# A chunked delta rule: squares, weights and one scaling leave VectorE, the base level is read from SBUF

### Which function is being tuned?

```python
k_n = k / (np.linalg.norm(k, axis=-1, keepdims=True) + 1e-06)
for t in range(S):
    y[:, :, t] = np.einsum('bhd,bhde->bhe', q[:, :, t], state)
    v_old = np.einsum('bhde,bhd->bhe', state, kt)
    state = state + bt[:, :, :, None] * np.einsum('bhd,bhe->bhde', kt, vt - v_old)
...
silu = g * (1.0 / (1.0 + np.exp(-g)))      # g = xn @ w_gate, val = xn @ w_val
return (silu * val @ w_out)
...
ye = np.maximum(x[mask] @ w1[e], 0.0) @ w2[e]
```

### What was edited?

In the heads:

- The base level no longer goes through TensorE (`base` is gone). `start` copies the pair elements of `nA` from SBUF into `T0`, whose diagonal was preset, and transposes that into `V[0]`; the first product of the levels waits for the transpose. `start` of half 0 stands ahead of the level-4 copies, half 1 behind them.
- From the third chunk on, GpSimd folds the squares from 48 to 12 per row in two additions, and VectorE sums 12 instead of 48.
- The last two coefficient products go from VectorE to GpSimd.
- The solved matrix is copied by ScalarE without scaling (`solution`); the coefficients multiply the right side `R` on GpSimd (`weigh`), and `chain_u` waits for that.
- Both parts of half 1's matrix come behind the third level's copies; the state of half 0 stands between the level-3 copies. The values of chunk n+1 are scaled one chunk later in GpSimd's order.
- The clearing of `US` goes from VectorE to GpSimd, and the filler matmuls (`keep_on`) of the heads are taken out.

In the MLP's first block the splits of parts 4 to 8 come one or two steps later (`SPLIT`), and ahead of the expert layer `keep_on(4)` becomes `keep_on(2)`.

```diff
-    cols = [j == i, -1.0 * (j < i), j > i]
-    for s in [1] + LEVELS:
+    cols = [j == i, -1.0 * (j < i), j > i, (i // 2 == j // 2) & (j < i)]
+    for s in LEVELS:
...
+    def coefs(eng, n, b):
+        eng.wait_ge(scale_step, 3 * n + 2)
+        eng.tensor_tensor(brinv[:], kinv[:], beta[:, b], ALU.mult).then_inc(scale_step, 1)
+        eng.wait_ge(scale_step, 3 * n + 3)
+        eng.tensor_tensor(coef[:, b], kinv[:], brinv[:], ALU.mult).then_inc(coef_done, 1)
...  gpsimd
             pool.tensor_tensor(ksq[:], kraw[:, b], kraw[:, b], ALU.mult).then_inc(ksq_done, 1)
+            if not I(n, 1):
+                for step in range(2):
+                    half = D >> step + 1
+                    pool.wait_ge(ksq_done, 3 * n - 1 + step)
+                    pool.tensor_tensor(ksq[:, :, 0:half], ksq[:, :, 0:half], ksq[:, :, half:2*half], ALU.add).then_inc(ksq_done, 1)
+        def weigh(m, b, h):
+            if h == 0: pool.wait_ge(lo_done[1], min(NCH, m + 2) * 2)
+            pool.wait_ge(r_done[h], m + 1)
+            pool.tensor_tensor(R[h][:], R[h][:], coef[:, b, units(h)].unsqueeze(2).to_broadcast([128, HP, D]), ALU.mult).then_inc(rs_done, 1)
...
         def body(n, b, rnd, par):
+            if not I(n, 1):
+                for h in range(2): weigh(n - 1, (b - 1) % NBUF, h)
+                if left(n, 1): values(n + 1, *at(b, rnd, 1))
             if left(n, 2): square(n + 2, *at(b, rnd, 2))
             if left(n, 1):
                 for h in range(2): low(n + 1, 1 - par, h)
             if left(n, 2):
+                pool.wait_ge(lo_done[1], n * 2 + 4)
+                coefs(pool, n + 2, at(b, rnd, 2)[0])
                 scales(n + 2, at(b, rnd, 2)[0])
-                values(n + 2, *at(b, rnd, 2))
...  scalar
+        def solution(m, h):
+            act.wait_ge(c_mm[h], m + 1)
+            act.wait_ge(u_mm[h], m)
+            act.activation(T1[h][:], pa[h], ACT.Copy).then_inc(t1_done[h], 1)
...  vector
         def start(n, h):
-            dve.wait_ge(b_mm[h], n + 1)
+            dve.wait_ge(a_done[h], n * 2 + 2)
             if I(n, 1): dve.wait_ge(v_preset, 2)
-            dve.copy_predicated(V[h][:, 0], mask(0), whole(h)).then_inc(v0_done[h], 1)
+            dve.copy_predicated(T0[h][:], mask(0), nA[h][:]).then_inc(v0_done[h], 1)
             dve.wait_ge(v0_done[h], n + 1)
-            dve.transpose(T0[h][:], V[h][:, 0]).then_inc(t0_done, 1)
+            dve.transpose(V[h][:, 0], T0[h][:]).then_inc(t0_done, 1)
...
-        def scaled(n, b, h):
-            dve.wait_ge(c_mm[h], n + 1)
-            dve.wait_ge(u_mm[h], n)
-            dve.tensor_tensor(T1[h][:], pa[h], coef[:, b, units(h)].unsqueeze(2).to_broadcast([128, HP, C]), ALU.mult).then_inc(t1_done[h], 1)
...
             for h in range(2):
                 turn(n, 1, h)
                 grow(n, 2, h)
-            if more: matrix(n + 1, nb, 1, 1)
-            if chain: state(m, bm, 0)
-            for h in range(2): grow(n, 3, h)
-            if chain: state(m, bm, 1)
+            for q in range(2):
+                if more: matrix(n + 1, nb, 1, q)
+                else: next(late)
+            for h in range(2):
+                grow(n, 3, h)
+                if chain: state(m, bm, h)
             if not more: next(late)
             if left(n, 2): square_sums(n + 2)
+            if more: start(n + 1, 0)
             for h in range(2): grow(n, 4, h)
-            if more:
-                for h in range(2): start(n + 1, h)
-            if left(n, 2): coefs(n + 2, at(b, rnd, 2)[0])
+            if more: start(n + 1, 1)
+            if left(n, 2): inverse(n + 2)
             for h in range(2): residue(n, h)
...  tensor
-        pe.wait_ge(hl_clear, 1)
-        keep_on(vps[:, 0], 12)
...
-            if h == 0: keep_on(vps[:, 1], 4)
...
-                    if m == h == 0: keep_on(chn[0], 8)
-                    if m == h == 0: keep_on(chn[1], 10)
...
-            if not chain: keep_on(chn[0], 6)
-            if more: base(n + 1, 1 - par, 0)
...  MLP, first block
+SPLIT = {0: 3, 2: 4, 4: 5, 5: 6, 6: 7, 7: 8}
-            if b == 0 and f + 3 < WPART - 1: weight_high(f + 3)
+            if b == 0 and f in SPLIT: weight_high(SPLIT[f])
...
-            if I(n, 1): keep_on(4)
+            if I(n, 1): keep_on(2)
```

More of the change, by code:

```diff
@@ L71, in mask @@
     def mask(l): return cst[:, (3+l)*C:(4+l)*C].bitcast(U32).unsqueeze(1).to_broadcast([128, HP, C])
-    eye16 = sb("eye16", [128, C], F16); nid16 = sb("nid16", [128, 128], F16)
+    nid16 = sb("nid16", [128, 128], F16)
     kvraw = place("kvraw", [128, NBUF, 2, NP, D], Map.XT); kraw = kvraw[:, :, 0]; vraw = kvraw[:, :, 1]; beta = sb("beta", [128, NBUF, NP])
@@ L97, in attention @@
     gp_mm = sem2("gp_mm"); bank_read = sem2("bank_read"); a_done = sem2("a_done"); cm_done = sem("cm_done"); hi_done = sem2("hi_done"); lo_done = sem2("lo_done")
-    b_mm = sem2("b_mm"); v0_done = sem2("v0_done"); t0_done = sem("t0_done"); turn_done = sem2("turn_done")
+    v0_done = sem2("v0_done"); t0_done = sem("t0_done"); turn_done = sem2("turn_done")
     p_mm = sem2("p_mm"); v_done = sem2("v_done"); tt_mm = sem2("tt_mm"); t_mm = sem2("t_mm"); tt_cp = sem2("tt_cp"); t_cp = sem2("t_cp")
     e_mm = sem2("e_mm"); e_cp = sem2("e_cp"); c_mm = sem2("c_mm"); t1_done = sem2("t1_done")
-    ks_mm = sem2("ks_mm"); r_done = sem2("r_done"); u_mm = sem2("u_mm"); u_cp = sem2("u_cp"); s_mm = sem2("s_mm"); s_done = sem2("s_done"); y_mm = sem2("y_mm");
+    ks_mm = sem2("ks_mm"); r_done = sem2("r_done"); rs_done = sem("rs_done"); u_mm = sem2("u_mm"); u_cp = sem2("u_cp"); s_mm = sem2("s_mm"); s_done = sem2("s_done"); y_mm = sem2("y_mm");
     y_out = sem2("y_out")
@@ L219, in low @@
                 elif h == 1: pool.wait_ge(lo_done[0], n * 2 + 2)
-                elif left(n, 1): pool.wait_ge(ksq_done, n + 2)
+                elif left(n, 1): pool.wait_ge(ksq_done, 3 * n + 4)
                 else: pool.wait_ge(vn_done, n + 1)
                 pool.tensor_tensor(HL[h][par][rows[g], 1, :, g], nA[h][rows[g]], HL[h][par][rows[g], 0, :, g], ALU.subtract).then_inc(lo_done[h], 1)
+        def weigh(m, b, h):
+            if h == 0: pool.wait_ge(lo_done[1], min(NCH, m + 2) * 2)
+            pool.wait_ge(r_done[h], m + 1)
+            pool.tensor_tensor(R[h][:], R[h][:], coef[:, b, units(h)].unsqueeze(2).to_broadcast([128, HP, D]), ALU.mult).then_inc(rs_done, 1)
         for h in range(2): clear(h, 0)
@@ L229, in gpsimd @@
         for h in range(2): low(0, 0, h)
+        pool.wait_ge(lo_done[1], 2)
+        coefs(pool, 1, 1)
         scales(1, 1)
+        for h in range(2):
+            pool.memset(US[h][:, 0], 0.0).then_inc(us_clear, 1)
         values(0, 0, 0)
         values(1, 1, 0)
+        for h in range(2):
+            pool.memset(US[h][:, 1:NBUF, 1], 0.0).then_inc(us_clear, 1)
         def body(n, b, rnd, par):
+            if not I(n, 1):
+                for h in range(2): weigh(n - 1, (b - 1) % NBUF, h)
+                if left(n, 1): values(n + 1, *at(b, rnd, 1))
             if left(n, 2): square(n + 2, *at(b, rnd, 2))
@@ L237, in body @@
             if left(n, 2):
+                pool.wait_ge(lo_done[1], n * 2 + 4)
+                coefs(pool, n + 2, at(b, rnd, 2)[0])
                 scales(n + 2, at(b, rnd, 2)[0])
-                values(n + 2, *at(b, rnd, 2))
         iterations(pool, body)
-        pool.wait_ge(lo_done[1], NCH * 2)
+        next(late)
+        for h in range(2): weigh(NCH - 1, (NCH - 1) % NBUF, h)
     def scalar(act, late):
@@ L271, in scalar @@
         act.wait_ge(const_in, 16)
-        for l in range(NL - 1):
+        for h in range(2): preset(T0[h][:])
+        for l in range(1, NL - 1):
             for h in range(2): preset(V[h][:, l])
@@ L278, in scalar @@
         for h in range(2): preset(V[h][:, NL])
+        root(1)
         for h in range(2): preset(E[h][:])
-        root(1)
+        act.wait_ge(masks_in, 16)
+        act.activation(nid16[:], ident, ACT.Copy, scale=-1.0).then_inc(const16, 1)
         def body(n, b, rnd, par):
@@ L283, in body @@
             chain = not I(n, 1); more = left(n, 1)
+            for h in range(2):
+                if chain: solution(m, h)
             for h in range(2): tt_copy(n, 0, h)
@@ L297, in body @@
                 tt_copy(n, 3, h); t_copy(n, 3, h)
+            if left(n, 2): root(n + 2)
             tt_copy(n, 4, 0); t_copy(n, 4, 0)
-            if left(n, 2): root(n + 2)
             tt_copy(n, 4, 1)
@@ L305, in scalar @@
         next(late)
+        for h in range(2): solution(NCH - 1, h)
         next(late)
@@ L315, in square_sums, with inverse @@
         def square_sums(n):
-            dve.wait_ge(ksq_done, n + 1)
-            dve.tensor_reduce(kss[:], ksq[:], AX.X, ALU.add).then_inc(kss_done, 1)
-        def coefs(n, b):
+            dve.wait_ge(ksq_done, 1 if I(n, 1) else 3 * n + 1)
+            dve.tensor_reduce(kss[:], ksq[:, :, 0:D if I(n, 1) else D // 4], AX.X, ALU.add).then_inc(kss_done, 1)
+        def inverse(n):
             dve.wait_ge(root_done, n + 1)
```

(68 more changed lines are left out.)

### What did one profiled run look like?

One profiled execution on the slowest core, in us unless ns is written; L12 is line 12 of the kernel. 1 busy time (PEld: TensorE's weight loads), 2 busy tenths in 40 slices (PEclk: granted clock), 3 DMA queues, 4 the chain that ended last, 5 costly groups with the idle time before them and its releaser, 6 DMA issues.

```text
span 1105.9 us, 29208 instructions
## 1 busy us (share of the span) xinstructions
PE 1055.1 (95%) x12666; PEld 935.1 (85%) x12666; DVE 621.5 (56%) x1144; ACT 406.0 (37%) x680; POOL 383.8 (35%) x322
## 2 busy tenths in 40 slices
PE   7899999999899999999999999999989999999996
PEld 5688888888788788888888888887979999999995
DVE  7899998999765525426235235253524455444521
ACT  5456655555544422222213213222322333323310
POOL 7334433432221321431422422324333444344521
PEclk8999999999899999999999999999989999999998
DMA  7233333343325103000100000000044452344100
GB/s 200 60 76 84 90 83 78 88 101 100 103 74 154 57 15 143 22 8 29 29 30 8 22 29 1 1 29 1 22 167 124 161 160 90 94 140 164 53 16 28
DMA packets 41832, 81.14 MB, mean 73 GB/s; under 512 B 9455, under 2 KB 29695, under 8 KB 41688
## 3 DMA queue, kind: packets, MB, share of 16 engines
q1 hardware_dynamic: 36840, 68.62, 21.0%
q0 software_dynamic: 4864, 10.65, 3.5%
HBM read 65.07 MB, written 15.58 MB: 73 GB/s over the span
## 4 chain that ended last, share of the span: by engine, by line
PE 78%; DVE 13%; issue 4%; DMA 2%; POOL 1%; ACT 1%; SPq 0%; DVEq 0%; POOLq 0%
PE gps L1124 12%; PE vps L1124 12%; PE ops L1226 12%; PE vps L1237 11%; PE ops L1140 11%; DVE V L349 3%; PE vps L435 2%; PE ops L525 2%; DVE KQ L337 2%; PE gps L449 2%; PE ops L1161 2%; PE vps L439 2%; DVE T L354 2%; PE ops L508 1%; PE ops L435 1%
## 5 line engine op out<-in xcount | busy, mean ns | idle before, releaser
L830 POOL TENSOR_TENSOR hl<-hf,hh 128x512 fp32r<-128x512 f32 x62 | 81.0, 1306 | 267.2 <-ACT hh L908 267.2
L1124 PE MATMUL gps<-XT,WG 128*128 128x512 f32 x648 | 162.7, 395 | 1.6 <-POOL XT L819 1.6
L1124 PE MATMUL vps<-XT,WG 128*128 128x512 f32 x648 | 158.9, 390 | 0.2 <-DVE xt L957 0.2
L1124 PEld LDWEIGHTS vps<-XT,WG 128*128 128x128 f32 x648 | 121.5, 188 | 25.8 <-DVE hf L1050 0.6
L1124 PEld LDWEIGHTS gps<-XT,WG 128*128 128x128 f32 x648 | 119.5, 188 | 24.9 <-POOL XT L819 1.7
L1046 DVE TENSOR_TENSOR gs<-gps,sig 128x512 f32<-128x512 f32 x72 | 49.7, 690 | 149.7 <-ACT sig L901 149.6
L258 ACT ACTIVATE Tt<-vps 128x512 f16<-128x512 f32 x120 | 71.4, 596 | 125.3 <-PE vps L435 122.5
L1105 DVE SCALAR_TENSOR_TENSOR h2l<-vps,h2h 128x480 fp32r<-128x480 f32 x64 | 42.0, 656 | 110.9 <-ACT h2h L940 110.9
L1140 PE MATMUL ops<-WO,hh 128*128 128x400 f32 x480 | 97.8, 345 | 2.2 <-POOL hl L830 2.2
L1140 PEld LDWEIGHTS ops<-WO,hh 128*128 128x128 f32 x480 | 87.9, 188 | 8.0 <-POOL hl L830 3.6
L940 ACT ACTIVATE h2h<-vps 128x480 fp32r<-128x480 f32 x64 | 36.4, 569 | 154.3 <-PE vps L1237 154.2
(11 more groups left out here) (184 smaller groups left out, 2061.8 us busy)
## 6 DMA issues: line engine op xcount, KB each, us to landing
raw<-in_w_experts SPq DMA_DIRECT2D x32, 768.0 KB, 6.9
kvraw<-in_k SPq DMA_DIRECT2D x24, 192.0 KB, 2.4
kvraw<-in_v SPq DMA_DIRECT2D x24, 192.0 KB, 2.5
x<-Y SPq DMA_DIRECT2D x48, 96.0 KB, 2.3
xr<-x SPq DMA_DIRECT2D x24, 192.0 KB, 2.4
KQ<-in_k_feat SPq DMA_DIRECT2D x22, 192.0 KB, 3.1
KQ<-in_q_feat SPq DMA_DIRECT2D x22, 192.0 KB, 3.6
x<-yo SPq DMA_DIRECT2D x5, 768.0 KB, 3.5
```

The costliest lines, as they stand in the source:

```text
L830: pool.tensor_tensor(low(n), hf[:, f % 2], high(n), ALU.subtract).then_inc(hl_done, 1)
L1124: mm = pe.matmul(out, WG[:, f // 4, 2 * lo + which, k*512+(f%4)*128:k*512+(f%4+1)*128], X[:, par, k], start=(k == 0 and i == 0), stop=(k = ...
```

### How long did it take before?

| | |
|---|---|
| median of 3 runs | 1112.48 us (1110.83 to 1115.85) |
| the profiled execution's own time | 1107.77 us |
| its span in the trace | 1105.9 us |
| busy share of the span: PE, DVE, ACT, POOL | 95%, 56%, 37%, 35% |
| heads | from the start to about 324 us |

### What did the forecast say?

VectorE and TensorE were taken to share the limit, busy 23.3 and 22.8 us of a 24.6 us chunk. 1112.5 - 16 (chunks) - 6 (start) - 1 (MLP) gave about 1089 us, range 1077 to 1102.

### What happened to the run time?

Faster: a run takes 1.0% less time than it did.

The changed kernel takes 1101.42 us in the median of 4 runs (1099.77 to 1103.28), against 1113.13 us (1110.83 to 1115.85) before: a ratio of 0.9898, with a 95% interval from 0.9868 to 0.9928. That is 11 to 12 us, about half of what was forecast. In the two later rounds of runs the kernel before had medians of 1109.18 us (25 runs) and 1107.54 us (10 runs), so kernels of different rounds are compared by their ratio to the kernel before of the same round, and not by their times.

What follows compares the result with a forecast made beforehand.

Steps and rivals of the forecast that it cites:

- the start: Beginning of the heads: clearings of US and filler matmuls leave the path, some of 8 us returns, 6 us counted.
- the MLP: MLP's first block, TensorE busy 23.3 of 25 us: the later splits may give 1 us.
- The step that failed: Chunks of the heads: work taken from VectorE saves 1.5 us per chunk, 16 us over 11 chunks.
- the sum of the rows: VectorE in one chunk: two scalings, most of the sum of squares and two small products go, 2.3 us by row means.
- The feared lengthening: Each chunk's right side, GpSimd weighting, TensorE chain grows over 1.5 us; with a lower-clock start about 1118 us; slower 0.05.

### Why was the prediction wrong?

The direction was right, and the sizes given to the start and to the MLP came out near the measured ones, the start's in part by luck; the size of the whole was not right. Forecast were 23 us (16 in the chunks, 6 at the start, 1 in the MLP), so about 1089 us; measured were 11.7 us by the medians, at the slow end of the stated range.

**The step that failed: 1.5 us saved per chunk, 16 us over 11 chunks.** A chunk in which TensorE makes no stop of its own takes 23.85 us in the trace of the kernel before and 23.55 us in that of the change (an undisturbed chunk, in what follows): 0.3 us saved, a fifth of the forecast. (Over ten chunks the one pair of traces differs by 5.5 us, but stops of TensorE that nothing in the profile explains add up to over 6 us in each of the two and fall in different chunks.) VectorE's work did fall, in such a chunk from 23.05 to 21.43 us, by 1.6 us where the sum of the rows had promised 2.3. The forecast judged both engines by a whole chunk, VectorE at 23.3 us and TensorE at 22.8 us of 24.6. It foresaw that the residue and the right side would wait for TensorE, and yet charged this with a third of the relief only; it was four fifths. The chunk has to be cut where the pace changes hands. The busy time of the kernel before, in one chunk: from the residue to the end of the first half's matrix, from there to the end of the state's update, and from there to the next residue.

```profile
core 0: us, PE busy (x) PEld busy (x) DVE busy (x) ACT busy (x) POOL busy (x), PEclk, DMA share, GB/s
119.08:126.15 7.07, 6.95 (x229) 6.42 (x226) 6.95 (x15) 1.25 (x3) 4.90 (x4) 1.00 0.58 130
126.15:137.37 11.22, 10.21 (x350) 9.11 (x349) 10.78 (x21) 8.75 (x17) 3.76 (x4) 1.00 0.25 67
137.37:142.92 5.55, 5.55 (x183) 4.87 (x176) 5.32 (x11) 4.11 (x9) 0.85 (x1) 1.00 0.26 70
```

The same three stretches of an undisturbed chunk of the changed kernel:

```profile
110.52:117.59 7.07, 7.02 (x233) 6.42 (x231) 6.03 (x12) 2.99 (x6) 6.28 (x7) 1.00 0.54 123
117.59:129.03 11.44, 10.53 (x358) 9.36 (x357) 10.94 (x22) 9.23 (x18) 6.28 (x7) 1.00 0.30 80
129.03:134.08 5.05, 4.27 (x139) 3.71 (x139) 4.46 (x10) 3.00 (x8) 0.67 (x3) 1.00 0.20 55
```

**The main cause of the measured outcome is that the work taken from VectorE lay in the first and the third of these stretches, and there TensorE was busy for 6.95 of 7.07 us and for 5.55 of 5.55 us already.** In the first, VectorE's work fell from 6.95 to 6.03 us and the stretch stayed at 7.1 us: the right sides and the residue now wait for TensorE. In the middle stretch, the only one in which TensorE has gaps (10.21 of 11.22 us busy, VectorE 10.78), the change takes nothing away; in its new order the same instructions keep VectorE busy for 10.94 us, and the stretch is 0.2 us longer; why was not separated. In the third 0.5 us were gained, where TensorE also lost one of its two runs of base products and is no longer full; VectorE waits 0.5 us there before the residue. So 0.5 us less 0.2 us is the 0.3 us of the chunk.

The chain of waits of the changed kernel shows the first stretch, here of the chunk after this one, as TensorE alone (start us, us, what):

```profile
134.26 0.47 PE vps L500 x16
134.72 0.89 PE ops L514 x26
...
135.84 0.34 PE vps L458 x8
136.18 0.89 PE ops L514 x26
...
137.31 0.34 PE vps L458 x8
137.65 0.64 PE gps L468 x9
```

In the kernel before, the chain went through VectorE here, with TensorE right beside it; a chain tells who came last, and not by how little.

Runs on the chip bear this out from four sides; all chunks here are undisturbed ones. With the solved matrix copied by VectorE again (1.36 us more of VectorE's instructions per chunk, in the first stretch) the chunk took 24.0 instead of 23.55 us, a third of what was added, and the whole 0.9912 of the time before, instead of 0.9898. With half of TensorE's products for the right side left out (about 1.1 us less TensorE work, in the same stretch) the chunk took 22.62 us and the whole 0.9815. With 0.86 us of VectorE's masked copies left out in the middle stretch, the chunk took 22.77 us. And the kernel before with the squares and coefficients alone moved to GpSimd, 0.86 us less of VectorE's busy time in the third stretch, took 0.9985 of its time, with an interval that holds 1: its third stretch became 0.42 us shorter and the first stretch behind it 0.42 us longer.

**What did gain.** Read from the pair of traces, 7.2 us up to the second residue, 0.3 us in each of the next nine chunks and 0.8 us behind the heads make about 10.6 us, an estimate that leaves out the last chunk, against 11.7 us measured. The start's part together with the base level, without any of VectorE's relief, took 0.9929 of the time before (interval 0.9887 to 0.9971), with an undisturbed chunk of 23.74 us; its interval overlaps the change's, and so the times can't share out the gain between the parts.

**The start: 6 us forecast, 6.2 us measured at the first residue and 7.2 us at the second.** The size was right, the source only in part, and so the agreement is partly luck. The forecast put it down to the clearings and the fillers, some 8 us on the path, of which 2 would come back; with these alone the first two residues came 2.4 and 3.7 us earlier. Part of what came back is in the early products: without the fillers 32 products of keys take 3.68 us, where 16 of them took 1.09 us right behind the fillers. The other half of the gain comes from other parts of the change; which of them was not separated.

**The MLP: 1 us forecast, 0.8 us measured** from the last residue to the end (783.0 and 782.2 us). That is within the spread of the traces: this stretch takes 783.0 to 784.9 us in the four kernels with the old MLP and 780.9 to 784.2 us in the four with the new one. The later splits close TensorE's gaps: in the first 89.3 us from the first product on it is busy 89.3 us instead of 86.9. Part of this is lost at the hand-over, where GpSimd weighs two right sides of 0.83 us before it makes the low half of x: from the start of the last residue's second half to the MLP's first product it is 8.4 us instead of 7.1.

**The feared lengthening did not come.** It would have come from GpSimd's weighting of the right side queueing behind its matrices. In the chunk of the chain above GpSimd stood idle for 0.16 and 0.56 us until VectorE's right sides came, and between 90 and 280 us the profile's list of waits names none of TensorE for GpSimd.

**Regimes within a chunk.** The Trainium skill bears on the failed step. The page "Perfetto Trace Analysis", section "Optimization Strategy", says that a kernel can have several regimes in which the most contended engine changes, and to look for gaps within one regime. This case agrees, on a scale of 5 to 11 us within each chunk, as the three stretches show.

**What stays open.** In the last chunk, where the MLP's first products mix with the heads, the profiled execution of the change ran TensorE at half its clock for long, and that of the kernel before did not. The busy time by stretch of the change there:

```profile
276.00:290.20 14.20, 12.46 (x375) 10.93 (x376) 8.26 (x14) 8.95 (x16) 4.04 (x3) 0.88 0.50 135
290.20:292.20 2.00, 0.05 (x3) 0.03 (x2) 1.14 (x2) 1.95 (x3) 1.05 (x1) 0.76 0.11 40
292.20:308.50 16.30, 16.30 (x195) 15.89 (x196) 9.23 (x21) 2.23 (x6) 3.43 (x1) 0.50 0.30 99
```

TensorE stood still for 2 us, with VectorE and ScalarE at work, and then ran 16.3 us at a granted clock of 0.50, the lower of its levels (1.2 of 2.4 GHz). The last chunk took 38.6 us there, 30.9 us in the kernel before and 33.4 to 37.4 us in the other six kernels traced. The kernel before with only the clearings and fillers of the start changed ran at 0.50 there too, from 295 to 310 us, so the long stretch at the lower clock does not need the parts that relieve VectorE. With one trace each, whether the change makes it more frequent can't be said. Open, too, is what stops TensorE where the profile names nothing.

### What carries over to other kernels?

Cut a pipelined period where the pace changes hands, and compare both engines stretch by stretch: relief of an engine that is busy for 95% of the period can be worth next to nothing in a stretch where its neighbour is at 98%. Work moved off an engine counts only in the stretch that this engine paces, so ask of every instruction that is moved in which stretch it stood. To find out which engine paces a stretch, leave out a known amount of one engine's work there and see whether the period follows, as it followed here: 0.93 us for 1.1 us of TensorE's work, 0.78 us for 0.86 us of VectorE's. Compare periods that nothing disturbs; here the medians of two kernels with the same work in a chunk differed by 0.45 us, their undisturbed chunks by 0.01 us.

### What was not expected of the hardware?

A VectorE instruction that reads two operands from SBUF stood still until the GpSimd instruction beside it had ended. The copy of the base level, which now reads its matrix from SBUF, takes 0.68 us alone, as from PSUM before (0.67); beside GpSimd's subtractions it took up to 1.22 us, and 738 ns in the mean instead of 667 (between 80 and 280 us). The starkest row is the first square of x (two operands, both the same tile in SBUF) in the MLP's preparation, in the kernel before; VectorE's timeline, and GpSimd's of the same moment:

```profile
300.46 3.34 DVE L961 CUSTOM_DVE_ANT_0 sq<-xr 128x384 f32<-128x384 f32 x1
...
303.96 0.56 DVE L961 CUSTOM_DVE_ANT_0 sq<-xr 128x384 f32<-128x384 f32 x1
```

```profile
299.96 3.44 POOL L824 TENSOR_TENSOR WG<-raw,WG 128x1536 fp32r<-128x1536 f32 x1 [15.46 <-ACT WG L870]
```

The same instruction takes 0.56 us when GpSimd is idle and 3.34 us here, ending at 303.80 us, 0.40 us after GpSimd's ends at 303.40. In the change it is 1.65 us in the same place, ending 0.42 us after GpSimd's. The Trainium skill states it: the page "SBUF — State Buffer", section "SBUF: two separate sides", says that VectorE and GpSimd share a pair of ports that one of them holds for a whole instruction, among others when VectorE has two inputs in SBUF and GpSimd reads SBUF. These rows agree with it. Here it cost little: in most chunks the copy of half 0 took 0.77 to 0.78 us and that of half 1, with GpSimd idle, 0.68 us. But moving an operand from PSUM to SBUF can make VectorE wait for GpSimd, as this copy did.
